# The decay mask multiplied out on TensorE and VectorE instead of loaded, and the first chunks loaded one at a time

## The diff under test

The host no longer sends the mask. It sends, for each head, a row of gamma^-n and a row of gamma^n times the scale, on one partition for each half of the heads, and a 128x128 triangle of zeros and ones. TensorE multiplies the two rows of a head to a 128x128 product, eight of them into two PSUM banks; VectorE multiplies each bank by the triangle and writes the mask where the table had it. The loads are put in the order of the chunks: factors, chunk 0's queries and keys, small decays and triangle, chunk 0's keys and values, and then chunk 1; the first two weight slots come one chunk later than before. Scores are computed chunk by chunk instead of one ahead, on TensorE and in VectorE's loop. The core of the diff (the new semaphores, the constants of the columns and the place of `factors` in the memory are left out; `T_WIDTH` grows by the 128 columns of the triangle, and `IN_DECAYS`, `IN_FACTORS` and `IN_WIDTH` are 512, 652 and 1676 columns):

```diff
@@ -75,14 +81,16 @@
     gamma = 1.0 - 2.0 ** (-5.0 - np.arange(H, dtype=np.float64))
     scale = 1.0 / np.sqrt(D)
     n = np.arange(C)
-    lag = n[None, :] - n[:, None]
-    mask = np.where(lag >= 0, gamma[:, None, None] ** np.maximum(lag, 0), 0.0) * scale
     by_row = gamma.reshape(PAIRS, 2).repeat(D, axis=1).T
-    table = np.zeros((P, T_WIDTH), np.float64)
-    table[:, T_MASK:T_KDEC] = mask.reshape(PAIRS, 2, C, C).transpose(2, 1, 0, 3).reshape(P, H * C)
-    table[:, T_QDEC:T_MASK] = (by_row[:, :, None] ** (n + 1) * scale).reshape(P, PAIRS * C)
-    table[:, T_KDEC:T_SDEC] = gamma[None, :] ** (C - 1 - n[:, None])
-    table[:, T_SDEC:] = by_row ** C
+    table = np.zeros((P, IN_WIDTH), np.float64)
+    table[:, 0:IN_DECAYS] = (by_row[:, :, None] ** (n + 1) * scale).reshape(P, PAIRS * C)
+    decays = table[:, IN_DECAYS:IN_FACTORS]
+    decays[:, 0:H] = gamma[None, :] ** (C - 1 - n[:, None])
+    decays[:, H:H + PAIRS] = by_row ** C
+    decays[:, H + PAIRS:] = n[None, :] >= n[:, None]
+    for half in range(2):
+        heads = gamma[half::2, None]
+        table[half * D, IN_FACTORS:] = np.stack([heads ** -n, heads ** n * scale], axis=1).reshape(-1)
     return table.astype(np.float32)
@@ -154,7 +163,9 @@
         mask = table[:, T_MASK:T_KDEC]
         q_decay = table[:, T_QDEC:T_MASK].rearrange("p (a i) -> p a i", a=PAIRS)
         k_decay = table[:, T_KDEC:T_SDEC].rearrange("p (h e) -> p h e", e=1)
-        s_decay = table[:, T_SDEC:T_WIDTH].rearrange("p (a e) -> p a e", e=1)
+        s_decay = table[:, T_SDEC:T_CAUSAL].rearrange("p (a e) -> p a e", e=1)
+
+        causal = table[:, T_CAUSAL:T_WIDTH].rearrange("p (e i) -> p e i", e=1)
 
         acc = [psum[:, n, :] for n in range(KC)]
         hidden = [psum[:, 5, :], psum[:, 6, :]]
@@ -163,6 +174,9 @@
             banks = ((0, 1), (5, 6))[g % 2] if g < EARLY else (4, 7)
             return [psum[:, n, :] for n in banks]
 
+
+        mask_product = [psum[:, 3, :], psum[:, 4, :]]
+
         def update(g):
             return psum[:, 2 if g < EARLY else 4, :]
@@ -365,20 +379,23 @@
                     sp.dma_start(out[d, :, tile * TB:(tile + 1) * TB], (raw_c if tile == 2 else raw_b)[:, d, :]
                                  ).then_inc(stored, 16)
 
+            for half in range(2):
+                row = slice(half * D, half * D + 1)
+                sp.dma_start(factors[row, :], table_in[row, IN_FACTORS:IN_WIDTH]).then_inc(factors_landed, 16)
             load_qk(0)
+            sp.dma_start(table[:, T_KDEC:T_WIDTH], table_in[:, IN_DECAYS:IN_FACTORS]).then_inc(decays_landed, 16)
+            load_kv(0)
             load_qk(1)
-            load_table(T_MASK, T_WIDTH, mask_landed)
-            load_kv(0)
-            load_table(T_QDEC, T_MASK, q_decay_landed)
+            sp.dma_start(table[:, T_QDEC:T_MASK], table_in[:, 0:IN_DECAYS]).then_inc(q_decay_landed, 16)
             load_kv(1)
             load_qk(2)
             load_kv(2)
-            load_plain(0, 0)
             load_qk(3)
             load_kv(3)
-            load_plain(0, 1)
+            load_plain(0, 0)
             load_qk(4)
             load_kv(4)
+            load_plain(0, 1)
             load_qk(5)
             load_kv(5)
             load_plain(0, 2)
@@ -444,15 +461,12 @@
                 c = g % NC
                 if g >= 2:
                     pool.wait_ge(y_done, g - 1)
+                if g == 0:
+                    pool.wait_ge(decays_landed, 16)
                 if g == 1:
                     pool.wait_ge(q_decay_landed, 16)
-                    decay_q(g)
-                    decay_k(g)
-                else:
-                    if g == 0:
-                        pool.wait_ge(mask_landed, 16)
-                    decay_k(g)
-                    decay_q(g)
+                decay_q(g)
+                decay_k(g)
                 if 0 < c < NC - 1:
                     pool.wait_ge(state_ready, states(g))
                     pool.tensor_tensor(aged[:, :, :], state[g % 2][:, :, :, :].rearrange("p a g d -> p a (g d)"),
@@ -778,17 +792,21 @@
                 dve.memset(t[:, :, :, :], 0.0).then_inc(zeroed, 1)
             dve.memset(one[:, :], 1.0).then_inc(consts_ready, 1)
             dve.memset(three[:, :], 3.0).then_inc(consts_ready, 1)
-            dve.wait_ge(mask_landed, 16)
+            dve.wait_ge(decays_landed, 16)
+            for half in range(2):
+                dve.wait_ge(mask_product_done, half + 1)
+                dve.tensor_tensor(mask[:, half * BANK:(half + 1) * BANK].rearrange("p (a i) -> p a i", a=PAIRS),
+                                  mask_product[half].rearrange("p (a i) -> p a i", a=PAIRS),
+                                  causal.to_broadcast([P, PAIRS, C]), ALU.mult).then_inc(mask_ready, 1)
             dve.wait_ge(zeroed, 2)
-            mask_scores(0)
+            dve.wait_ge(mask_ready, 2)
             for g in range(EARLY):
-                if g + 1 < EARLY:
-                    mask_scores(g + 1)
+                mask_scores(g)
+                if g:
+                    rest_of_x(g - 1)
                 renew_state(g)
                 if g >= FIRST - 1:
                     split_lo(0, g - (FIRST - 1))
-                if g < FIRST:
-                    rest_of_x(g)
             split_lo(0, EARLY - (FIRST - 1))
             step(0, 0)
             mask_scores(EARLY)
@@ -947,26 +965,29 @@
                     pe.matmul(y(2)[:, 0:2 * D], zeros, zeros, start=True, stop=True)
 
             keep_busy(WARM_UP)
+            pe.wait_ge(factors_landed, 32)
+            for a in range(PAIRS):
+                for half in range(2):
+                    row = slice(half * D, half * D + 1)
+                    row_factor, column_factor = (factors[row, (2 * a + i) * C:(2 * a + i + 1) * C] for i in range(2))
+                    mm = pe.matmul(mask_product[half][:, a * C:(a + 1) * C], row_factor, column_factor,
+                                   start=True, stop=True)
+                    if a == PAIRS - 1:
+                        mm.then_inc(mask_product_done, 1)
             pe.wait_ge(zeroed, 2)
 
             score(0)
-            score(1)
             keep_busy(FILL[0])
             read_out(0)
             renew(0)
+            score(1)
             keep_busy(FILL[1])
-            score(2)
-            read_state(1)
-            renew(1)
-            read_out(1)
-            for g in range(2, FIRST):
-                score(g + 1)
+            for g in range(1, EARLY):
+                if g > 1:
+                    score(g)
+                read_state(g)
                 renew(g)
-                read_state(g)
                 read_out(g)
-            renew(FIRST)
-            read_state(FIRST)
-            read_out(FIRST)
 
             pe.wait_ge(x_ready, FIRST)
             to_hidden(0, 0)
```

More of the change, by code:

```diff
@@ L69 @@
 T_SDEC = T_KDEC + H
-T_WIDTH = T_SDEC + PAIRS
+T_CAUSAL = T_SDEC + PAIRS
+T_WIDTH = T_CAUSAL + C
+IN_DECAYS = PAIRS * C
+IN_FACTORS = IN_DECAYS + H + PAIRS + C
+IN_WIDTH = IN_FACTORS + PAIRS * 2 * C
 def decay_tables():
@@ L118, in retention_ffn_kernel @@
             table = sb("table", [P, T_WIDTH], at=att)
-            sb("gap", [P, 5616], at=att)
+            factors = sb("factors", [P, PAIRS * 2 * C], at=att)
+            sb("gap", [P, 5616 - C - PAIRS * 2 * C], at=att)
             aged = sb("aged", [P, PAIRS, 2 * D], at=att)
@@ L193, in linear @@
             return lin[:, k, :] if k < 2 else g_c[:, 2 * p + 3 - k, :]
-        mask_landed = sem("mask_landed")
+        factors_landed = sem("factors_landed")
+        decays_landed = sem("decays_landed")
         q_decay_landed = sem("q_decay_landed")
@@ L203, in retention_ffn_kernel @@
         consts_ready = sem("consts_ready")
+        mask_product_done = sem("mask_product_done")
+        mask_ready = sem("mask_ready")
         q_dec_ready = sem("q_dec_ready")
@@ L324, in load_kv @@
                 sp.dma_start(source(g)[1][:, cols], kv_in[g // NC, g % NC, :, cols]).then_inc(landed(g, 2)[0], 16)
-            def load_table(first, last, landed):
-                sp.dma_start(table[:, first:last], table_in[:, first:last]).then_inc(landed, 16)
             def load_plain(layer, f):
```

## The computation

```python
def _attn_ref(q, k, v):                     # q, k, v: [2, 8, 768, 64] float32
    B, H, S, D = q.shape
    gamma = 1.0 - 2.0 ** (-5.0 - np.arange(H))
    scale = 1.0 / np.sqrt(D)
    state = np.zeros((B, H, D, D))
    for t in range(S):
        state = gamma[None, :, None, None] * state + np.einsum('bhd,bhe->bhde', k[:, :, t], v[:, :, t])
        y[:, :, t] = scale * np.einsum('bhd,bhde->bhe', q[:, :, t], state)
    return y
...
x = attn_out.transpose(0, 2, 1, 3).reshape(1536, 512)
h = x @ moe_w_in                            # [512, 2048]
x = (np.maximum(h, 0.0) + np.log1p(np.exp(-np.abs(h)))) @ moe_w_out
h = x @ moe2_w_in
out = (h * np.clip(h + 3.0, 0.0, 6.0) / 6.0) @ moe2_w_out
```

## Baseline

| what | before |
|---|---|
| time, median of 3 runs | 564.55 us (564.3 to 565.47) |
| time of the profiled execution, its span | 564.43 us, 562.6 us |
| TensorE matmuls busy | 554.6 us, 99% of the span |
| VectorE, ScalarE, GpSimd busy | 401.6, 268.8, 186.6 us |
| chain of waits that ended last | TensorE 95%, DMA 1%, VectorE 1%, SyncE's queue 1% |
| DMA | 58.42 MB, mean 104 GB/s; 310, 255 and 200 GB/s in the first three of 40 slices |
| load of mask and small factors | 1 issue, 518.0 KB, 5.4 us from issue to landing |
| loads of the leading queries and keys, of keys and values | 8 of 256.0 KB, 6.1 us; 4 of 512.0 KB, 8.1 us (medians) |

### One profiled run, no edit

How to read it: one execution, slowest core, us unless ns; L and a number is a source line. 1 busy time by engine, 2 the same in 40 slices (tenths; PEclk the granted TensorE clock), 3 DMA queues, 4 the chain that set the end, 5 groups by cost and what they waited for, 6 DMA issues and landing times.

```text
span 562.6 us, 7536 instructions
## 1 busy us (share of the span) xinstructions
PE 554.6 (99%) x2784; PEld 459.2 (82%) x2784; DVE 401.6 (71%) x615; ACT 268.8 (48%) x435; POOL 186.6 (33%) x208
## 2 busy tenths in 40 slices
PE   7999999999999999999999999999999999999997
PEld 6988888888788888888888888887888888888886
DVE  3776575778797777778666566778688878877653
ACT  1263434567677777777122523454544443434211
POOL 3804330007656555530000000007676766610000
PEclk9999999999999999999999999999999999999999
DMA  8656352222222222221324223231324222221521
GB/s 310 255 200 209 121 199 76 61 89 75 77 76 75 76 75 76 75 76 38 112 79 148 93 95 112 76 105 51 101 58 139 72 76 76 75 76 40 185 76 75
DMA packets 24901, 58.42 MB, mean 104 GB/s; under 512 B 2081, under 2 KB 2081, under 8 KB 24865
## 3 DMA queue, kind: packets, MB, share of 16 engines
q1 hardware_dynamic: 24864, 57.95, 31.7%
HBM read 54.79 MB, written 3.15 MB: 103 GB/s over the span
## 4 chain that ended last, share of the span: by engine, by line
PE 95%; DMA 1%; DVE 1%; SPq 1%; ACT 0%; issue 0%; DVEq 0%
PE psum L892 30%; PE psum L894 29%; PE psum L893 29%; PE psum L886 2%; PE psum L846 2%; PE psum L875 2%; PE psum L862 2%; DMA qk_lead<-qk_in 1%; DVE form_lo L696 1%; SPq L318 0%; DVE g_lo L721 0%; DVE g_lo L717 0%; SPq L324 0%; SPq L327 0%; ACT lin L523 0%
## 5 line engine op out<-in xcount | busy, mean ns | idle before, releaser
L892 PE MATMUL psum<-g_hi,w_out 128*128 128x512 f32 x384 | 150.2, 391 | 0.0
L894 PE MATMUL psum<-g_hi,w_out 128*128 128x512 f32 x384 | 149.4, 389 | 0.0
L893 PE MATMUL psum<-g_lo,w_out 128*128 128x512 f32 x384 | 149.4, 389 | 0.0
L430 POOL TENSOR_TENSOR sums<-stage 128x256 f32<-128x256 f32 x16 | 16.1, 1008 | 242.9 <-DMA stage<-weights_in 242.9
L743 DVE TENSOR_TENSOR sums_h<-psum,sums_h 128x512 f32<-128x512 f32 x96 | 64.4, 685 | 44.1 <-PE psum L894 44.1
L892 PE MATMUL psum<-form_hi,w_in 128*128 128x512 f32 x224 | 87.4, 390 | 1.6 <-DVE form_lo L696 1.6
L893 PE MATMUL psum<-form_lo,w_in 128*128 128x512 f32 x224 | 87.2, 389 | 0.0
L894 PE MATMUL psum<-form_hi,w_in 128*128 128x512 f32 x224 | 87.1, 389 | 0.0
L892 PEld LDWEIGHTS psum<-g_hi,w_out 128*128 128x128 f32 x384 | 72.1, 188 | 15.9 <-issue 1.2
L894 PEld LDWEIGHTS psum<-g_hi,w_out 128*128 128x128 f32 x384 | 72.1, 188 | 15.1
L893 PEld LDWEIGHTS psum<-g_lo,w_out 128*128 128x128 f32 x384 | 72.1, 188 | 14.8
(11 more groups left out here) (94 smaller groups left out, 792.5 us busy)
## 6 DMA issues: line engine op xcount, KB each, us to landing
stage<-weights_in SPq DMA_DIRECT2D x80, 512.0 KB, 3.8
qk<-qk_in SPq DMA_DIRECT2D x16, 256.0 KB, 4.1
kv<-kv_in SPq DMA_DIRECT2D x6, 512.0 KB, 3.9
qk_lead<-qk_in SPq DMA_DIRECT2D x8, 256.0 KB, 6.1
kv_lead<-kv_in SPq DMA_DIRECT2D x4, 512.0 KB, 8.1
out_t<-raw_b SPq DMA_DIRECT2D x8, 256.0 KB, 4.6
out_t<-g_c SPq DMA_DIRECT2D x4, 256.0 KB, 2.1
table<-table_in SPq DMA_DIRECT2D x1, 518.0 KB, 5.4
```

Of the source, the lines that this page charges most:

```text
L430: pool.tensor_tensor(s1, a21, a22, ALU.add).then_inc(sums_ready, 1)
L892: pe.matmul(to, w[0], x[0], start=start, stop=False)
L893: pe.matmul(to, w[0], x[1], start=False, stop=False)
L894: return pe.matmul(to, w[1], x[0], start=False, stop=stop)
```

## On the chip

The kernel needs nearly the same time, 0.28% more.

| what | after |
|---|---|
| time, median of 22 runs | 566.59 us (564.3 to 567.91) |
| the kernel before, 22 runs beside them | 564.62 us median (564.09 to 567.68) |
| ratio after to before, 95% interval | 1.0028 [1.0019, 1.0037] |
| time of the profiled execution, its span | 566.89 us, 565.1 us |
| TensorE matmuls busy | 558.4 us, 99% of the span |

What follows compares the result with a forecast made beforehand. TensorE was taken as the bound behind the first chunks' attention: read-out 1.05 us earlier, then 19.2 instead of 19.0 us to the feed-forward, leaving 0.85 us; less 0.1 us, 563.8 us, between 562.8 and 564.8 us.

Steps and rivals of the forecast that it cites:

- a start of the feed-forward about 0.75 us earlier: First feed-forward matmul on TensorE, before at 28.47 us: 0.85 us gained, less 0.1 us that the weight split may take.
- What counts is where the feed-forward starts: TensorE hardly pauses from the first feed-forward matmul at 28.47 us, so the change is worth what it moves that start.
- Chunk 0's values land near 7.7 us: Loads: values before at 9.41 us, now behind 1104 KB instead of 2054 KB, 2.6 us less, against 0.9 us of factor issues.
- The read-out then begins at 8.4 us, behind the decays, two mask multiplications and the masking: First read-out: decays at 5.7 us, multiplications 1.25 us, masking as much again, handing over 0.2 us; 1.05 us earlier.
- The decays land at 5.7 us: Load of 72 KB of decays: chunk 0's queries at 4.46 us, plus 0.9 us of issues and 0.3 us for the decays.
- From read-out to feed-forward 19.2 us instead of 19.0 us: TensorE's stretch after the first read-out: same work plus a 1.1 us score, less the 0.61 us wait and small gaps.
- The second score of 1.1 us: TensorE: the second score now stands behind the first read-out and adds 1.1 us to the stretch up to the feed-forward.
- the 0.61 us wait for a load: Before, the third score waited 0.61 us for its inputs until 13.18 us; this wait for chunk 2 falls away.
- The way to the other side: each read-out waits for its own masking, 0.6 us in each of four chunks: Scores no longer computed a chunk ahead delay the read-outs; the time is then 566.2 us; chance of slower 0.08.

## Looking back

### Why the prediction was wrong

The prediction said 563.8 us, a start of the feed-forward about 0.75 us earlier. The kernel took 566.59 us, and its profile starts the feed-forward 2.56 us later, at 31.03 us instead of 28.47 us.

**The main cause: the eight one-row mask products kept TensorE at half speed through the first chunk's score and fill.** (The fill is matmuls of zeros that the kernel issues ahead of a read-out to keep TensorE busy.) In the kernel before, six 128-row matmuls of warm-up ran from 1.45 to 4.38 us, and the first score behind them already took 1.20 us. In the changed kernel the same warm-up is followed by one-row products, and products, first score and fill take 2.08, 2.08 and 2.87 us; the first read-out, the first work wholly at full speed, begins at 11.12 us. With the products made 64 rows high (of zeros, which leaves a plain triangle as the mask) and nothing else changed on TensorE, score and fill take 1.32 and 1.60 us, the read-out begins at 9.79 us, and the slowdown is gone: the ratio to before is 0.9995 [0.9986, 1.0004] instead of 1.0028 [1.0019, 1.0037]. Put into the kernel before, one-row products of zeros delay its read-out from 9.45 to 12.69 us in the profile (565.83 us median), and products of 64 rows only to 10.32 us (564.64 us), where a load held the second score until 7.63 us. Ten of the twelve one-row runs took 565.48 us or more, eleven of the twelve 64-row runs 565.03 us or less.

The clock is on record in the traces. The first record of the full clock (2.4 GHz) begins at 4.58 us in the kernel before and at 11.00 us in the changed one, at 6.73 us in the changed one with 64-row products, and in the kernel before with the products put in at 12.40 us (one row) and 4.93 us (64 rows). At each of these moments the passes become about twice as fast: a pass of the fill takes 0.24 us before it (2.87 us for twelve) and 0.13 us behind it (1.60 us). The stretch ahead of the first record has no record of its own, and the clock column counts it as 1.00; that it is the level of 1.2 GHz is read from the passes.

The Trainium skill, "TensorE: Matmul & The Clock Gate", Part 1, "What's actually happening", says that the throttled half-rate clock is TensorE's default state and that activity releases it. The traces agree: every profile here begins with passes of the warm-up at 0.24 us, and the first clock record in each is the one of the full clock.

Point by point:

- *What counts is where the feed-forward starts.* Right: span less that start is 534.0 to 534.2 us in all six profiles, of the kernels before and after and of the four variants.
- *Chunk 0's values land near 7.7 us.* Right: their first use moved from 9.41 to 7.65 us.
- *The read-out then begins at 8.4 us, behind the decays, two mask multiplications and the masking.* This step failed: the read-out began at 11.12 us. The sum held VectorE's part of the new chain, but neither the products on TensorE, 2.08 us, nor the score and the fill that stand behind them on the same engine, and it took TensorE's speed for granted. In the changed kernel products end at 6.39 us, the mask is made until 7.79 us, the score ends at 8.40 us, the masking at 9.82 us, and the fill holds the read-out until 11.12 us.
- *The decays land at 5.7 us.* Too early: issued at 2.29 us, they took 3.8 us to land, so until 6.1 us. With 64-row products they took 4.7 us, VectorE waited for them until 6.98 us, and the read-out came at 9.79 us, 0.34 us later than before. So in that profile the new chain used up what the lighter loads had brought although the fill no longer held the read-out.
- *From read-out to feed-forward 19.2 us instead of 19.0 us.* It took 19.91 us (31.03 - 11.12), and 19.90 us and 19.92 us in the profiles with 64-row products and with the new order alone. The second score of 1.1 us now stands in this stretch, only the 0.61 us wait for a load left it, and the fifth read-out waits 0.44 us for a masking that stands behind the weight split.
- *The way to the other side: each read-out waits for its own masking, 0.6 us in each of four chunks.* The time came out close to its 566.2 us, but by chance, for another reason. Only the fifth read-out waited, 0.44 us; in the other chunks state and update work covered the masking. The new order with the mask still loaded measured a ratio to before of 1.0 [0.9989, 1.001].

Of the 2.56 us in the profile, 1.33 us thus go to TensorE's half speed (read-out at 11.12 against 9.79 us), 0.34 us to the chain that makes the mask, and 0.89 us to the order behind the read-out (19.91 against 19.02 us). This is one execution of each kernel, and the first two shares hang on when the decays landed, 0.9 us later with 64-row products than in the changed kernel: with equal landing more would go to the half speed. In the times, the order alone cost nothing measurable.

What stays open: why the clock stayed low behind the one-row products, through 4.7 us of a score of 64 rows and a fill of 128 rows in the changed kernel, and how much chance there is in the moment at which it rises. With the same passes on TensorE up to then it rose at 4.93 us in one 64-row profile and at 6.73 us in the other. Of 22 runs of the changed kernel the fastest took 564.3 us and the slowest 567.91 us, and of twelve runs of the kernel before with one-row products two took 564.4 us; no trace shows when the clock rose in these.

### What to carry to other kernels

Do not take matmuls of few rows at the start of a kernel for free filler: here eight one-row products behind a short warm-up went with half speed until 11.00 and 12.40 us, and it showed in what was meant to hide behind them. When a load is replaced by computing, count the whole new chain, on every engine in program order, and not only the step that replaces the load; here the engine's queue (products, score, fill) was longer than the wait it removed. And where a clock column reads 1.00 from the very start, compare the durations of equal passes from stretch to stretch: here they took 0.24 and 0.13 us under the same 1.00, because the trace had no clock record for the slow ones.

### What was not expected of the hardware

- Two kernels that differ in the rows of eight products alone had the full clock from 4.93 us (64 rows, 1.44 us for 16 passes) and from 12.40 us (one row; products, two scores and fill took 2.08, 3.78 and 2.72 us).
- In the changed kernel TensorE was busy without a gap from 1.45 to 11.12 us, and the full clock is on record only from 11.00 us.
- The same passes do not fix the moment: with 64-row products it came at 4.93 us in one kernel, inside the products, and at 6.73 us in another, behind them.
- The load of 70 KB, fifth in its queue, took 3.8 us from issue to landing in the changed kernel's profile and 4.7 us with 64-row products, where VectorE waited for it until 6.98 us.
